# Attention beside chunk 1 computed from unsplit keys and queries in units of two heads; scores of reversed sign; last g_hi and weight splits placed elsewhere

### Which function is being tuned?

```python
# attention: 2 batches x 8 heads x 768 x 64, n_sink 4, window 128
scores = scale * np.matmul(q, k.transpose(0, 1, 3, 2))
keep = is_sink | in_window            # causal window of 128, and the first 4 keys
scores = np.where(keep, scores, -1e9)
a = np.exp(scores - scores.max(-1, keepdims=True))
a = a / (a.sum(-1, keepdims=True) + 1e-09)
x = np.matmul(a, v)                   # -> 1536 tokens x 512
# layer 1: w_in 512 x 2048, w_out 2048 x 512
h = x @ w_in
g = np.where(h >= 1, h, np.where(h <= -1, 0.0, (h + 1) ** 2 / 4))
x = g @ w_out
# layer 2, same sizes
h = x @ w_in2
g = np.where(h > 0, h, np.exp(np.minimum(h, 0)) - 1)
return g @ w_out2
```

### What does the change do?

The attention that runs beside chunk 0 takes q and k as loaded, a pair of heads at once (one head in partitions 0 to 63, the other in 64 to 127). A step of it, a unit, is 128 queries of both heads instead of 256 queries of one: two float32 matmuls of 64 rows instead of four matmuls of parts on 128. Scores are multiplied by -SCALE, so that the reduction is a minimum whose result is the exponent's bias as it stands; this holds in every attention of the kernel. `part_hi` of a chunk's tile 15 moves from `between` to right behind that tile's activation. The weights of layer 1 are split one group a tile from tile 4 of chunk 5 on (even tiles `w_in`, odd tiles `w_out`), where each even tile had two; one group more is left for the first chunk of layer 1.

```diff
+        def in_units(c):
+
+
+            return isinstance(c, int) and c == 1
...
+        def splits_before(c, h):
+
+            return (c - 2) * HEADS + h
+
+        def parts_of(c, n):
+
+            return [(n % 2, hh) for hh in range(2)] if in_units(c) else [(j, n % 2) for j in range(QB)]
...
-            if t % 2 == 0 and t >= 4:
-                found.append(NW + 2 * ((t - 4) // 2) + 1)
+            if t % 2 == 1 and 5 <= t < FT - 1:
+                found.append(NW + 2 * ((t - 5) // 2) + 1)
...
-            load_head(1, 0)
-            load_head(1, 1)
+            load_pair(0)
+            load_pair(1)
...
-            for h in range(2, HEADS):
-                load_head(1, h)
-                if h > 2 * 2 and h % 2 == 1:
-                    load_values(1, h // 2)
+            for p in range(2, PAIRS):
+                load_pair(p)
+                load_values(1, p)
...
+            def unit_scores(c, u):
+                p, j = u // 2, u % 2
+                pe.wait_ge(pair_loaded[p % 2], (p // 2 + 1) * 32)
+                if not begins(c, u):
+                    pe.wait_ge(exp_done, heads_before(c, u) * QB)
+                for hh in range(2):
+                    dims = slice(HD * hh, HD * (hh + 1))
+                    pe.matmul(s_ps[hh][:, 0:SW], qs[dims, p % 2, j * P:(j + 1) * P], ks[dims, p % 2, j * SW:(j + 1) * SW],
+                              start=True, stop=True).then_inc(scores_ready, 1)
...
                     pe.wait_ge(probs_t_copied, heads_before(c, h))
-                start = hh * (SW + NS)
-                for n, (j, col) in enumerate(((0, start), (0, start + P), (1, start), (1, start + P))):
+                blocks = [(j, hh * (SW + NS) + block * P) for j, hh in parts_of(c, h) for block in range(2)]
+                for n, (j, col) in enumerate(blocks):
                     last = pe.transpose(t_ps[:, n * P:(n + 1) * P], probs[:, j, col:col + P], ident[:, :])
                 last.then_inc(probs_t_ready, 1)
...
-                            scores(attend, h)
+                            (unit_scores if in_units(attend) else scores)(attend, h)
...
-                act.wait_ge(first_neg_max, p + 1)
+                act.wait_ge(first_max, (p + 1) * 2 * QB)
                 if p >= IN_FLIGHT:
                     act.wait_ge(first_probs_t, 2 * (p - IN_FLIGHT + 1))
                 for hh in range(2):
                     for j in range(QB):
                         nc.scalar.activation(seen_probs(p, hh)[:, SEEN_OF[j]], banks[hh][:, SEEN_OF[j]], ACT.Exp,
-                                             bias=tops[:, p % IN_FLIGHT, hh, j:j + 1],
+                                             scale=-1.0, bias=tops[:, p % IN_FLIGHT, hh, j:j + 1],
...
-                act.wait_ge(neg_max_ready, heads_before(c, h) + 1)
-                for j in range(QB):
-                    nc.scalar.activation(probs[:, j, hh * SW:(hh + 1) * SW], s_ps[j][:, 0:SW], ACT.Exp, bias=top[:, hh, j:j + 1],
-                                         accum_out=total[:, hh, j:j + 1]).then_inc(exp_done, 1)
+                act.wait_ge(max_done, (heads_before(c, h) + 1) * QB)
+                for n, (j, hh) in enumerate(parts_of(c, h)):
+                    nc.scalar.activation(probs[:, j, hh * SW:(hh + 1) * SW], s_ps[n][:, 0:SW], ACT.Exp, scale=-1.0,
+                                         bias=top[:, h % 2, n:n + 1], accum_out=total[:, h % 2, n:n + 1]).then_inc(exp_done, 1)
 
...
+                if in_units(c):
+                    half_of_both = probs_t[:, :, h % 2 * 2 * P:(h % 2 + 1) * 2 * P]
+                    nc.scalar.copy(half_of_both, t_ps[:, :].rearrange("p (h n) -> p h n", h=2)).then_inc(probs_t_copied, 1)
+                else:
+                    nc.scalar.copy(probs_t[:, h % 2, :], t_ps[:, :]).then_inc(probs_t_copied, 1)
...
-                    if h > 0:
+                    if h > 0 and not in_units(c):
                         split_head(c, h)
...
             def between(of_last, layer, last, c, at_last, at_chunk, attend=None):
 
-                part_hi(of_last, last, FT - 1)
                 split_x(layer, c, at_chunk)
                 if attend is not None:
                     split_head(attend, 0)
@@ -712,6 +742,8 @@
...
                     activate(layer, c, t)
+                    if t == FT - 1:
+                        part_hi(layer, c, t)
                     if attend is not None:
                         behind_layer(attend, t)
...
-            split_head(1, 0)
             layer_chunk(0, 0, 1, splits_first)
...
-                        nc.vector.tensor_tensor_reduce(seen, seen, mask[:, SEEN_OF[j]], SCALE, LOWEST, ALU.add, ALU.max,
+                        nc.vector.tensor_tensor_reduce(seen, seen, mask[:, SEEN_OF[j]], -SCALE, HIGHEST, ALU.add, ALU.min,
                                                        tops[:, p % IN_FLIGHT, hh, j:j + 1]).then_inc(first_max, 1)
-                dve.wait_ge(first_max, (p + 1) * 2 * QB)
-                at_once = tops[:, p % IN_FLIGHT, :, :]
-                nc.vector.tensor_scalar(at_once, at_once, -1.0, None, ALU.mult).then_inc(first_neg_max, 1)
...
-                hh = h % 2
-                mask_at = NS if hh == 0 else 0
                 if h == 0:
                     dve.wait_ge(mask_ready, c + 1)
-                for j in range(QB):
-                    dve.wait_ge(scores_ready, heads_before(c, h) * QB + (j + 1))
+                for n, (j, hh) in enumerate(parts_of(c, h)):
+                    dve.wait_ge(scores_ready, heads_before(c, h) * QB + (n + 1))
                     dve.sem_inc(waited_dve, 1)
-                    nc.vector.tensor_tensor_reduce(s_ps[j][:, 0:SW], s_ps[j][:, 0:SW], mask[:, mask_at + j * MW:mask_at + j * MW + SW],
-                                                   SCALE, LOWEST, ALU.add, ALU.max, top[:, hh, j:j + 1]).then_inc(max_done, 1)
-                dve.wait_ge(max_done, (heads_before(c, h) + 1) * QB)
-                nc.vector.tensor_scalar(top[:, hh, :], top[:, hh, :], -1.0, None, ALU.mult).then_inc(neg_max_ready, 1)
+                    mask_at = j * MW + (NS if hh == 0 else 0)
+                    nc.vector.tensor_tensor_reduce(s_ps[n][:, 0:SW], s_ps[n][:, 0:SW], mask[:, mask_at:mask_at + SW],
+                                                   -SCALE, HIGHEST, ALU.add, ALU.min, top[:, h % 2, n:n + 1]).then_inc(max_done, 1)
+                if in_units(c):
+
+                    dve.sem_inc(qk_lo_ready, 1)
...
-                for j in range(QB):
+                for n, (j, hh) in enumerate(parts_of(c, h)):
                     v = probs[:, j, hh * SW:(hh + 1) * SW]
-                    nc.vector.tensor_scalar(v, v, total[:, hh, j:j + 1], None, ALU.mult).then_inc(probs_ready, 1)
+                    nc.vector.tensor_scalar(v, v, total[:, h % 2, n:n + 1], None, ALU.mult).then_inc(probs_ready, 1)
...
-                    if h > 0:
+                    if h > 0 and not in_units(c):
                         split_head(c, h)
...
-            split_head(1, 0)
             layer_chunk(0, 0, 1, splits_first)
...
+        if c == 0:
+            q_pairs = q[b, :, s:s + CT].reshape(PAIRS, 2, CT, HD).swapaxes(2, 3).reshape(PAIRS, P, CT)
+            k_pairs = k_t[c, :, 0].reshape(PAIRS, P, QB * (WIN + n_sink))
```

More of the change, by code:

```diff
@@ L51 @@
 MASKED = -1e9
-LOWEST = -3.0e38
+HIGHEST = 3.0e38
 SPLITS_ALONE = {0: [0], 1: [1], 2: [2]}
@@ L79, with build @@
 IN_FLIGHT = 2
-def build(nc, qk_first, v_first, q_t, k_t, v_w, v_s, w_in, w_out, ident_d, out, n_sink, window):
+def build(nc, qk_first, v_first, q_pairs, k_pairs, q_t, k_t, v_w, v_s, w_in, w_out, ident_d, out, n_sink, window):
     NS = n_sink
@@ L153, in build @@
         first_qk_loaded, first_v_loaded = [sem(f"first_qk_loaded{p}") for p in range(PAIRS)], [sem(f"first_v_loaded{p}") for p in range(PAIRS)]
-        first_scores, first_max, first_neg_max, first_exp = sem("first_scores"), sem("first_max"), sem("first_neg_max"), sem("first_exp")
+        first_scores, first_max, first_exp = sem("first_scores"), sem("first_max"), sem("first_exp")
         first_sum, first_inv, first_probs, first_probs_t = sem("first_sum"), sem("first_inv"), sem("first_probs"), sem("first_probs_t")
@@ L157, in build @@
         qk_loaded = [sem(f"qk_loaded{n}") for n in range(4)]
+        pair_loaded = [sem("pair_loaded0"), sem("pair_loaded1")]
         v_loaded = [sem("v_loaded0"), sem("v_loaded1")]
@@ L167, in build @@
         bent_ready, qk_hi_ready, qk_lo_ready = sem("bent_ready"), sem("qk_hi_ready"), sem("qk_lo_ready")
-        max_done, neg_max_ready, sum_done, inv_ready, probs_ready = sem("max_done"), sem("neg_max_ready"), sem("sum_done"), sem("inv_ready"), sem("probs_ready")
+        max_done, sum_done, inv_ready, probs_ready = sem("max_done"), sem("sum_done"), sem("inv_ready"), sem("probs_ready")
         zeros_set, sinks_lo_ready = sem("zeros_set"), sem("sinks_lo_ready")
@@ L209, in pairs_before @@
             return (c - 1) * PAIRS + p
+        def in_units(c):
+            return isinstance(c, int) and c == 1
```

(64 more changed lines are left out.)

### Where does the old version spend its time?

How to read it: one execution, slowest core, us unless ns; L and a number is a source line. 1 busy time by engine, 2 the same in 40 slices (tenths; PEclk the granted TensorE clock), 3 DMA queues, 4 the chain that set the end, 5 groups by cost and what they waited for, 6 DMA issues and landing times.

```text
span 638.3 us, 12201 instructions
## 1 busy us (share of the span) xinstructions
PE 618.0 (97%) x4164; PEld 552.0 (86%) x4164; DVE 339.7 (53%) x899; ACT 387.9 (61%) x926; POOL 74.4 (12%) x147
## 2 busy tenths in 40 slices
PE   5799999999999999999999999999999999999997
PEld 3688899999999999999999988888888888888886
DVE  6799958766775677487646653222332222322221
ACT  5888877776886787787767764333443334533333
POOL 5213212221221223023000000000000000000000
PEclk9999999999999999999999999999999999999999
DMA  8664212320321222123054500000100000100001
GB/s 280 223 217 142 81 41 66 106 67 27 102 89 40 64 89 89 40 64 104 0 192 145 193 1 0 2 0 1 66 0 0 0 1 1 66 0 0 0 0 66
DMA packets 15276, 42.49 MB, mean 67 GB/s; under 512 B 2852, under 2 KB 4536, under 8 KB 15248
## 3 DMA queue, kind: packets, MB, share of 16 engines
q0 software_dynamic: 7040, 20.57, 10.5%
q1 hardware_dynamic: 8208, 21.56, 9.7%
HBM read 38.98 MB, written 3.15 MB: 66 GB/s over the span
## 4 chain that ended last, share of the span: by engine, by line
PE 85%; DVE 7%; ACT 4%; issue 2%; DMA 0%; ACTq 0%; SPq 0%; DVEq 0%
PE h_ps L510 13%; PE h_ps L512 12%; PE h_ps L511 12%; PE y_ps L525 9%; PE y_ps L527 9%; PE y_ps L526 9%; PE s_ps L525 3%; PE s_ps L527 3%; PE s_ps L526 3%; PE o_ps L493 3%; PE t_ps L473 2%; DVE wout_lo L845 1%; PE s_ps L463 1%; PE s_ps L464 1%; DVE win_lo L845 1%
## 5 line engine op out<-in xcount | busy, mean ns | idle before, releaser
L510 PE MATMUL h_ps<-x_hi,win_hi 128*128 128x256 f32 (+1 forms) x576 | 185.7, 322 | 0.8 <-DVE g_full L869 0.3
L512 PE MATMUL h_ps<-x_hi,win_lo 128*128 128x256 f32 (+1 forms) x576 | 182.3, 317 | 0.0
L511 PE MATMUL h_ps<-x_lo,win_hi 128*128 128x256 f32 (+1 forms) x576 | 181.6, 315 | 0.0
L525 PE MATMUL y_ps<-g_hi,wout_hi 128*128 128x256 f32 (+1 forms) x480 | 145.8, 304 | 1.8 <-DVE g_lo L858 1.8
L527 PE MATMUL y_ps<-g_hi,wout_lo 128*128 128x256 f32 (+1 forms) x480 | 144.9, 302 | 0.0
L526 PE MATMUL y_ps<-g_lo,wout_hi 128*128 128x256 f32 (+1 forms) x480 | 144.3, 301 | 0.0
L510 PEld LDWEIGHTS h_ps<-x_hi,win_hi 128*128 128x128 f32 x576 | 108.3, 188 | 9.3 <-DVE g_full L869 1.2
L512 PEld LDWEIGHTS h_ps<-x_hi,win_lo 128*128 128x128 f32 x576 | 108.8, 189 | 8.4
L511 PEld LDWEIGHTS h_ps<-x_lo,win_hi 128*128 128x128 f32 x576 | 108.3, 188 | 8.0
L873 DVE SCALAR_TENSOR_TENSOR g_full<-g_full,h_ps 128x512 f32<-128x512 f32 x48 | 33.0, 687 | 151.9 <-ACT g_full L680 151.9
L858 DVE TENSOR_TENSOR g_lo<-g_full,g_hi 128x256 fp32r<-128x256 f32 (+1 forms) x144 | 73.7, 512 | 52.9 <-ACT g_hi L665 52.2
(11 more groups left out here) (110 smaller groups left out, 814.3 us busy)
## 6 DMA issues: line engine op xcount, KB each, us to landing
ks<-in_k POOLq DMA_DIRECT2D x40, 260.0 KB, 2.9
raw<-in_w_in SPq DMA_DIRECT2D x11, 512.0 KB, 4.0
raw<-in_w_out SPq DMA_DIRECT2D x11, 512.0 KB, 4.1
qs<-in_q POOLq DMA_DIRECT2D x40, 128.0 KB, 2.8
vals<-in_v POOLq DMA_DIRECT2D x20, 192.0 KB, 3.0
out_y<-xy SPq DMA_DIRECT2D x12, 256.0 KB, 2.1
xy<-in_w_in SPq DMA_DIRECT2D x5, 512.0 KB, 5.2
xy<-in_w_out SPq DMA_DIRECT2D x5, 512.0 KB, 4.1
```

Source lines behind the costliest of these rows:

```text
L510: pe.matmul(o, win_hi[:, k, f], x_hi[:, k, :], start=(k == 0), stop=False)
L511: pe.matmul(o, win_hi[:, k, f], x_lo[:, k, :], start=False, stop=False)
L512: last = pe.matmul(o, win_lo[:, k, f], x_hi[:, k, :], start=False, stop=(k == KT - 1))
L525: pe.matmul(o, wout_hi[:, t, cols], g_hi[:, t % GR, :], start=begin, stop=False, skip_group_check=True)
```

### How fast was the old version?

| | |
|---|---|
| median of 3 (lowest to highest) | 638.5 us (638.13 to 640.57) |
| the profiled execution, time / span | 640.01 / 638.3 us |
| PE, PEld, ACT, DVE busy in the span | 618.0, 552.0, 387.9, 339.7 us |
| 40 to 60 us (inside chunk 0): PE, ACT, DVE busy of 20 | 17.98, 18.37, 18.02 us |
| 92 to 151 us (chunk 1): PE, ACT, DVE busy of 59 | 58.67, 45.07, 40.69 us |
| 327 to 368 us (chunk 5): PE, ACT, DVE busy of 41 | 40.55, 30.50, 26.97 us |
| PE idle for `g_lo` at the end of chunk 5 | 0.5 us, once |

### Did it help?

Change in run time: -0.83%.

| | before | changed |
|---|---|---|
| median of 7 (lowest to highest) | 638.50 us (637.99 to 641.57) | 633.76 us (631.72 to 636.42) |
| ratio to before, 95% interval | | 0.9917 (0.9897 to 0.9938) |
| the profiled execution, time / span | 640.01 / 638.3 us | 635.29 / 633.3 us |
| PE, ACT, DVE busy in the span | 618.0, 387.9, 339.7 us | 618.7, 382.8, 324.3 us |
| 40 to 60 us: PE, ACT, DVE busy of 20 | 17.98, 18.37, 18.02 us | 20.00, 17.11, 15.41 us |

What follows compares the result with a forecast made beforehand. TensorE bounds chunks 1 to 5 and layer 1, ScalarE and VectorE hold it up beside chunk 0; 4.2 + 1.6 + 0.5 + 0.3 = 6.6 us takes 638.5 to 631.9 us, range 629.3 to 636.0.

Steps and rivals of the forecast that it cites:

- two terms of chunk 0: Beside chunk 0: about 1.2 us at the start not gained, and 0.2 us added per unit, 1.6 us in all.
- Chunk 0 is held up by ScalarE and VectorE: Beside chunk 0 both are busy over 18 of 20 us; at most 7.0 us to be had by removing head splits.
- TensorE then bounds it, but for 1.2 us at the start: Chunk 0 becomes TensorE's except where the first weight splits still lead; 5.8 us come free, net 4.2 us.
- a unit costs it 0.2 us more: Beside chunk 0, float32 matmuls add 0.2 us of TensorE a unit, 1.6 us in all.
- Two float32 matmuls of 260 columns cost up to 0.96 us: In each unit beside chunk 0, up to 0.96 us against 0.48 us for four split matmuls.
- The overlap of row halves: In the units' float32 matmuls, the two heads' row halves overlap in part, giving 0.2 us added a unit.
- Four chunk ends give 0.4 us each: At the end of chunks 1 to 4, an earlier g_hi removes TensorE's wait for g_lo, 1.6 us in all.
- Chunk 5 gives 0.5 us: Beside chunk 5, even weight splits of layer 1 give back about 0.5 us.
- The opening gives 0.3 us: Ahead of chunk 0, the missing sign flips give 0.3 us.
- The other side: Beside chunk 0: serial float32 scores, 3.8 us more TensorE, and small steps still binding; about 641 us; slower had chance 0.04.
- The second half: Part of the other side: the chunk 0 stretch stays bound by the order of small ScalarE and VectorE steps.

Runs made afterwards that it cites:

- the units alone: Changed kernel with sign flips, place of the last g_hi and two weight groups a tile as before; 635.03 us, ratio 0.9947.
- the sign alone: Kernel before with only the multiplications by -1 dropped and minimum for maximum; 638.38 us, ratio 0.998.
- two kernels with the same instructions there: Changed kernel with each unit's score matmuls issued twice, row halves in turn or head by head; 637.91 us and 635.73 us.
- the second profile: Changed kernel run again unaltered; median 633.99 us, ratio 0.9902, profiled span 630.1 us.
- The second profiles: Kernel before and changed kernel, each run again unaltered; medians 639.7 us (one run) and 633.99 us (six runs).

### Why was the prediction right: the stages add up as forecast, though two terms of chunk 0 were off against each other, and a clock and a matmul pitch drawn by chance lay over them?

The change made the kernel 4.7 us faster by medians (638.50 to 633.76 us; forecast 631.9 us). The main cause is that ScalarE and VectorE no longer set the pace beside the first chunk: from its first activation to the next chunk's it took 61.5 us in place of 65.8. Point by point:

- **Chunk 0 is held up by ScalarE and VectorE, and the splits of keys and queries are the load that goes.** Right. With the units alone the stretch took 62.0 us, with the sign alone 64.1, and with the splits' work put back into the changed kernel, nobody waiting for it, 64.0. In the changed kernel TensorE was busy for 20.00 of the 20 us from 40 to 60 us (17.98 before).
- **TensorE then bounds it, but for 1.2 us at the start, and a unit costs it 0.2 us more.** Right that TensorE bounds it: doubling the units' matmuls lengthened the chunk by 3.9 us. The gain of 4.3 us (forecast 4.2) was in part luck: the start costs 0.7 us and a unit 0.3, so that 0.5 us too much and 0.8 us too little (eight units) nearly cancelled, in a chunk that is 3.1 us longer than a later one.
- **Two float32 matmuls of 260 columns cost up to 0.96 us, by the opening's four in 1.42 us.** The bound was read from matmuls at half pace: the same group takes 0.93 us at full pace. A float32 matmul of 64 rows and 260 columns measured 0.22 us, two of them 0.44, no more than the four split ones (0.48). The overlap of row halves that the forecast assumed was not seen. What the units cost beside it is the change between float32 and split matmuls: (0.64 - 0.44) us around the two matmuls and (0.32 - 0.12) us for the first split one behind them. So the addition the forecast put down to the matmuls themselves is the change of kind.
- **Four chunk ends give 0.4 us each.** Right: 1.4 us off chunks 1 to 4 together, 1.5 with the place of the last g_hi changed alone, against 1.6 forecast.
- **Chunk 5 gives 0.5 us.** Mis-sized: one weight group a tile is worth 1.0 us (46.4 to 45.4 us in kernels with the same matmul pitch), since the wait for g_lo is 0.7 us in them (0.5 in the profiles before) and the matmuls behind it start 0.117 us apart, ahead of it 0.113. Between the two first profiles the chunk gave 2.3 us; 1.3 of that is a pitch of 0.118 against 0.113 us a matmul that two kernels with the same instructions there also showed apart (47.0 and 45.4 us), and belongs to no part of the change.
- **The opening gives 0.3 us.** Not to be told from two profiles of each kernel (25.5 and 25.7 us before, 25.6 after, at full clock). Over all eight profiles at full clock the three with reversed sign average 25.35 us and the five without 25.62, which agrees but is hardly more than their spread.
- **The other side (serial scores, chunk 0 still bound by small steps, 641 us).** The scores do run one behind the other, but at 0.3 us more a unit that is 2.4 us in place of 3.8. The second half did not come: once the splits are gone, it is TensorE's work that sets the chunk's length.

What lay over the sum is TensorE's clock in the opening. In about half of the executions of either kernel (39 of 74 before, 7 of 13 changed) it fell from 2.4 to 1.2 GHz for part of the first 28 us, which costs 2.8 to 3.0 us. In the first profile of the changed kernel TensorE had stood idle for 1.9 us (18.9 to 20.7 us) before it fell at about 22 us, and chunk 0 began at 28.7 us; in the second it did not fall and the span was 630.1 us. With matmuls of zeros in the idle stretches 1 of 18 executions fell, of all kernels without them 77 of 154, so TensorE's idleness in the opening is what lets the clock fall. Whether a given execution falls is chance: the second profile has the same idle stretch of 1.9 us. The changed kernel is 5.9 us faster among executions at full clock (638.34 to 632.42) and 6.2 among the others (641.33 to 635.17), near the 6.6 us forecast. The second profiles, both at full clock, have spans of 638.0 and 630.1 us, and less the 1.3 us of the pitch that is 6.6 us; the median difference of 4.7 us compares seven executions of before whose median, 638.50 us, lies with those at full clock, with seven of the changed kernel of which four had the clock low. The Trainium skill, "TensorE: Matmul & The Clock Gate", section "Part 1: The HAM clock gate (the 'warmup' mystery)", subsection "What's actually happening", has it that the throttled state is the default and activity releases it. The trace agrees: the first matmuls of every profile ran at half pace, and with zeros in all the idle stretches the clock stayed up in 12 of 12 executions.

What decides between the two pitches of the matmuls is open. The execution seems to draw it, and not the kernel: the kernel before had the slow one in both of its profiles, but 27 of its 35 executions at full clock took 638.06 to 638.53 us, about 1.5 us less than those two (640.01 and 639.7 us). A stall can change it: with the units alone, matmuls at the end of chunk 5 start 0.113 us apart ahead of a wait of 0.7 us and 0.117 us apart behind it. No run tried to set it.

### What carries over to other kernels?

Where two helper engines pace a stretch, compare its length with that of the same stretch later in the kernel: the difference bounds the gain, and work taken off the helpers gives it back only down to there, whichever part comes first. Before a difference of half a per cent is explained from two profiles, cut both into stages and look at the granted clock of each: where one stage moved without a reason in the diff, take a draw of the execution for likelier than the change, and hold the profile's span against those of the timed executions, since even two profiles can both show the rarer draw. An opening that leaves TensorE idle is worth filling, even with matmuls of zeros, if they end before their successor could start: here the median went from 633.76 and 633.99 us to 631.78.

### What was not expected of the hardware?

- Matmuls of 256 columns at full granted clock, TensorE never idle, start every 0.113 or every 0.118 us, and keep to one of the two for 30 us on end (267 or 257 matmuls): 1.3 to 1.6 us over chunk 5 of this kernel.
- In most profiles the first 12 to 13 us ran at half pace (four matmuls with 768 columns in all in 1.66 in place of 0.93 us) though the granted clock is shown as 1.00 there; it can be read only from the durations. With zeros from 1.5 us on, both profiles had full pace by 8.9 and 9.5 us; without, two of twelve had, and fell to 1.2 GHz between 10 and 12 us.
- Put between split matmuls, two float32 matmuls cost about 0.4 us for the change of kind, as much again as for themselves.
- A float32 matmul of 64 rows and 260 columns is two instructions and 0.22 us, as much as two split matmuls, in either order of the row halves.
